# Two MLPs on one core: another order of PSUM banks for MLP 1's chunks

## What was changed

MLP 1's chunks of a half took the banks 2, 3, 0, 1 in turn; now they take 2, 0, 3, 1. The waits for a free bank are changed to fit. The down products of MLP 2's chunks 5, 6 and 7 stood behind MLP 1's chunks 0, 2 and 3; now they stand behind 1, 3 and 4.

```diff
         def first_bank(cc):
-            return hid[:, (cc + 2) % 4, :]
+            return hid[:, (2, 0, 3, 1)[cc % 4], :]
...
-            if cc < 2:
-                return g2_ready, blk * NC + done - 3 + cc
-            return num_ready, blk * NC + done - 3 + cc
+            if cc % 2 == 0:
+                return g2_ready, blk * NC + done - (3 if cc == 0 else 2)
+            return num_ready, blk * NC + done - (1 if cc == 1 else 0)
...  # ScalarE, ahead of the reciprocals of chunks 0 and 1
-                                act.wait_ge(g1_ready, n * NC + half * HALF + 4 + cc)
+                                act.wait_ge(g1_ready, n * NC + half * HALF + 3 + 2 * cc)
...  # TensorE
-                        if has2(left) and not last(n) and cc in (0, 2, 3):
-                            down2_chunk(left, left_c - LAG2 + (0, 2, 3).index(cc))
+                        if has2(left) and not last(n) and cc in (1, 3, 4):
+                            down2_chunk(left, left_c - LAG2 + (1, 3, 4).index(cc))
...
-                                pe.wait_ge(g1_ready, n * NC + half * HALF + 7 + cc)
+                                pe.wait_ge(g1_ready, n * NC + half * HALF + 6 + 2 * cc)
...
-                            pe.wait_ge(g1_ready, n * NC + HALF + 6)
+                            pe.wait_ge(g1_ready, n * NC + HALF + 7)
```

## What the kernel has to compute

```python
w = softmax(weight_gen)                       # 7 taps, 8 heads
x = einsum('bshk,bskhg->bshg', w, windows(x)) # causal window of 7 rows
h = x @ w_in1;  x = (h - tanh(h)) @ w_out1    # MLP 1
h = x @ w_in2                                 # MLP 2
P = a[0] + a[1]*h + a[2]*h**2 + a[3]*h**3
Q = 1 + abs(b[0])*abs(h) + abs(b[1])*h**2
out = (P / (Q + 1e-6)) @ w_out2
```

## The kernel as it stood

| | |
|---|---|
| median of 3 runs | 1337.93 us (1336.36 to 1338.67) |
| the profiled execution's own time | 1338.51 us |
| its span | 1336.7 us |
| TensorE (PE) busy | 1270.6 us, 95% |
| ScalarE (ACT) busy | 1205.1 us, 90% |
| VectorE (DVE) busy | 1165.5 us, 87% |
| GpSimd (POOL) busy | 976.8 us, 73% |
| granted TensorE clock | 0.996 of full |

### Profiler output for the unedited kernel

The page is one execution under the profiler, slowest core; times in us unless marked ns, Lnnn a source line. Parts: engine busy times, 40 slices in busy tenths (PEclk is TensorE's granted clock), DMA queues, the critical chain, the costliest instruction groups (busy, mean ns, idle before and its releaser), DMA issues.

```text
span 1336.7 us, 20487 instructions
## 1 busy us (share of the span) xinstructions
PE 1270.6 (95%) x6016; PEld 1069.2 (80%) x6016; DVE 1165.5 (87%) x1770; ACT 1205.1 (90%) x1940; POOL 976.8 (73%) x712
## 2 busy tenths in 40 slices
PE   1889999999999999999999999999999999999977
PEld 1678888888888888888888888888888888888865
DVE  6989988889898888988888898888988888898798
ACT  2479999999999999999999999999999999999987
POOL 5677697777878777788777879777788877745533
PEclk9989999999999999999999999999999999999999
DMA  8311000000100001010000000000010010000000
GB/s 198 88 34 34 1 22 25 12 33 2 42 0 12 33 12 33 0 45 0 12 33 12 33 0 12 32 12 33 0 45 0 12 33 12 1 1 13 1 12 13
DMA packets 12256, 31.57 MB, mean 24 GB/s; under 512 B 1220, under 2 KB 7490, under 8 KB 11712
## 3 DMA queue, kind: packets, MB, share of 16 engines
q1 hardware_dynamic: 11936, 31.19, 7.6%
q10 hardware_dynamic: 288, 0.00, 0.0%
HBM read 24.89 MB, written 6.29 MB: 23 GB/s over the span
## 4 chain that ended last, share of the span: by engine, by line
DVE 35%; issue 26%; POOL 23%; ACT 9%; PE 5%; DMA 1%; POOLq 1%; DVEq 0%; ACTq 0%; SPq 0%
POOL g_lo L272 8%; DVE work L564 7%; DVE hid L571 6%; DVE work L577 5%; DVE work L666 5%; POOL mix_sum L177 4%; POOL prod L189 4%; POOL work L287 4%; DVE work L662 4%; DVE g L613 2%; POOL mixed L173 2%; ACT L353 2%; DVE work L571 2%; ACT g_hi L317 1%; ACT work L374 1%
## 5 line engine op out<-in xcount | busy, mean ns | idle before, releaser
L272 POOL TENSOR_TENSOR g_lo<-g,g_hi 128x512 fp32r<-128x512 f32 x256 | 336.6, 1333 | 196.8 <-ACT g_hi L317 195.0
L287 POOL TENSOR_TENSOR work<-work 128x512 f32<-128x512 f32 x256 | 331.3, 1294 | 140.1 <-ACT work L374 137.3
L437 PE MATMUL acc<-down,work 128*128 128x192 f32 x2048 | 381.0, 329 | 22.4 <-DVE work L577 19.0
L437 PEld LDWEIGHTS acc<-down,work 128*128 128x128 f32 x2048 | 342.0, 190 | 63.9 <-DVE work L577 45.0
L410 PE MATMUL hid<-in_hi,up_hi 128*128 128x512 f32 x512 | 239.1, 467 | 12.2 <-DVE g L613 5.1
L613 DVE TENSOR_TENSOR g<-hid,g 128x512 f32<-128x512 f32 x256 | 173.0, 686 | 60.0 <-ACT g L346 59.0
L662 DVE TENSOR_TENSOR work<-work,hid 128x512 f32<-128x512 f32 x256 | 174.2, 680 | 57.5 <-ACT work L370 57.4
L374 ACT ACTIVATE work<-work,slope 128x512 f32<-128x512 f32 x256 | 208.0, 813 | 0.0
L317 ACT CAST g_hi<-g 128x512 fp32r<-128x512 f32 x256 | 158.3, 618 | 54.1 <-DVE g L613 50.2
L411 PE MATMUL hid<-in_lo,up_hi 128*128 128x512 f32 x512 | 204.5, 399 | 0.0
L412 PE MATMUL hid<-in_hi,up_lo 128*128 128x512 f32 x512 | 204.1, 399 | 0.0
(11 more groups left out here) (75 smaller groups left out, 2049.2 us busy)
## 6 DMA issues: line engine op xcount, KB each, us to landing
x_rows<-in_x SPq DMA_DIRECT2D x14, 960.0 KB
out<-res SPq DMA_DIRECT2D x16, 384.0 KB, 2.3
work<-in_moe_w_in SPq DMA_DIRECT2D x2, 1024.0 KB, 11.1
work<-in_moe_w_in SPq DMA_DIRECT2D x4, 512.0 KB, 14.1
taps<-in_weight_gen SPq DMA_DIRECT2D x16, 112.0 KB, 2.0
work<-in_moe_w_out SPq DMA_DIRECT2D x1, 1536.0 KB, 22.4
down<-in_moe_w_out SPq DMA_DIRECT2D x1, 1536.0 KB, 9.9
x_rows<-in_x SPq DMA_DIRECT2D x1, 768.0 KB
```

The lines of the kernel that those rows point to most:

```text
L272: nc.gpsimd.tensor_tensor(g1_lo[:, cc, :], g1[:, cc % G_SLOTS, :], g1_hi[:, cc, :].bitcast(F32), ALU.subtract).then_inc(lo1_ready, 1)
L287: nc.gpsimd.tensor_tensor(quad[:, jj % W_SLOTS, :], quad[:, jj % W_SLOTS, :], lin[:, jj % A_SLOTS, :], ALU.mult).then_inc(q_ready, 1)
L437: mm = nc.tensor.matmul(acc2[:, t // 2, t % 2 * D:(t % 2 + 1) * D], acts[:, t * P:(t + 1) * P], down2[:, c, :], start=(c == 0 and t % 2 == ...
```

## A guess before measuring

No engine's busy share bounds it; a nearly idle-free ScalarE-VectorE chain does, sometimes kept waiting by TensorE. 0.76 us x 15 blocks = 11 us, less a little: 10 us, so 1328 us, 8 in 10 between 1323 and 1336.

## Timing with the edit

The edit saved 1.4% of the run time.

The changed kernel took 1318.57 us (median of 4 runs, 1318.13 to 1320.09) beside 1337.7 us for the kernel before (median of 4 runs, 1336.36 to 1338.67): 0.9857 of its time, 95% interval 0.9844 to 0.9869. That is 19 us, nearly twice what was forecast, and outside the range. The profiled execution took 1318.13 us, its span 1316.3 us against 1336.7 us.

A forecast was written before the change was run, and what follows sets the result against it.

The forecast's parts named there:

- the prediction's sum: Second-half tanh wait over the whole run: 0.76 us a block x 15 blocks = 11 us saved.
- Only this wait is on the path: Second half of a block: only the fifth chunk's tanh wait on TensorE costs time, 0.76 us a block.
- less a little where VectorE takes over the wait: Deduction from the 11 us where ScalarE would wait for VectorE instead, leaving 10 us saved.
- The term for the tanh wait in the second half: MLP 1's fifth chunk comes some 1.5 us earlier, so its tanh wait goes: 0.76 us a block.
- the filled stall is worth nothing in the first half: First half of a block: ScalarE waits for no TensorE result there, so filling the stall gains nothing.
- The strongest way to the other side: Fifth chunk waits for the first subtraction; TensorE loses 0.2 us in each of 32 halves: 1344 us; slower given 0.09.

The follow-up runs named there:

- the four kernels with the old banks: Kernel before (1337.7 us) and it with only the products moved (1332.07 us); both again without the taps' maximum subtraction from the third block (1332.0, 1331.21 us).
- the four with the new: Kernel after (1318.57 us) and it with chunk 7's products ahead of the fifth chunk (1332.6 us); both again without the taps' maximum subtraction (1318.98, 1326.46 us).
- All eight traces: Profiles of eight kernels: before, products moved alone, stall filled alone, both; each with and without the taps' maximum subtraction; 1318.57 to 1337.7 us.

## Afterwards

### Why the prediction was wrong in size

The direction was right: the change saved time by taking waits on TensorE out of ScalarE's way. The size was not: 10 us were forecast, 19 us came (1337.7 to 1318.57 us). A block of 512 tokens went from 79.56 to 78.29 us, 1.27 us less, where 0.76 us had been put down.

The main cause of the measured gain is TensorE's order at the seam between two halves, with both of its parts together. With the second chunk of MLP 1 set into TensorE's stall and the products of MLP 2's last chunk set behind the fifth chunk of MLP 1, a block is 0.78 us shorter, measured with a VectorE instruction left out that would blur it, the subtraction of the taps' maximum, once a block (79.09 to 78.31 us). That is the gain that had been forecast. What failed is that nothing else was expected to gain. The other 0.49 us of the 1.27 us are a side effect on VectorE, and the first blocks gained besides.

The same in sums, from the first copied result to the last, 15 steps: the kernel before took 1333.0 - 172.9 = 1160.1 us. Without that VectorE instruction it took 1326.0 - 171.1 = 1154.9 us, 5.2 us less, and with the change as well 1313.3 - 169.8 = 1143.5 us, another 11.4 us less, where the prediction's sum had 11 us. The kernel after itself took 1312.6 - 169.2 = 1143.4 us. Ahead of the first result came 3.7 us. Together that is the span's 20.4 us, within rounding.

- **"Only this wait is on the path", and "less a little where VectorE takes over the wait".** This is the step that failed. "This wait" is the tanh of MLP 1's fifth chunk waiting for TensorE. VectorE was taken for a possible loss, and it gave 0.49 us a block more. Its subtraction of the taps' maximum, behind MLP 1's fifth chunk, took 1.07 us before, where it began 0.47 us into a GpSimd instruction of 1.29 us, and held back MLP 1's sixth subtraction; ScalarE waited 0.41 us for that. Once the fifth chunk came earlier, it began near the end of a GpSimd instruction and took 0.39 us. Leaving it out made the kernel before 6.8 us faster (1338.76 to 1332.0 us) and the kernel after not at all (1318.98 us). All of the 0.50 us a block that the moved products gave alone was this: without the instruction, moving them left the block at 79.08 us against 79.09 us. That the change moved the subtraction to a better place was luck; nothing in the change aims at it. That it was stretched could be seen in the trace of the kernel before, where a VectorE instruction of the same shape, the product that ends the softmax, took 0.39 us.

- **The first blocks.** Not in the sum at all. In the old order bank 0, which MLP 2's first chunk needs, held MLP 1's seventh chunk, in the new order its sixth. In the first block that has work of MLP 2, VectorE also mixes, and TensorE stood idle for 3.40 us there before, 1.33 us after, until VectorE had freed the bank. The wait was 3.39 to 3.41 us in the four kernels with the old banks and 1.32 to 1.33 us in the four with the new, whatever the products' place, so this is the banks' doing. ScalarE's first cast at the next seam came at 123.60 us before and at 121.10 us after, 2.5 us earlier. The first result was copied out at 172.9 us before and 169.2 us after, 3.7 us earlier, behind one second half that has the other gains too.

- **The term for the tanh wait in the second half.** The prediction took the whole wait of the fifth chunk's tanh on TensorE, 0.76 us a block, for the gain. It was nearly right, in part by luck. By the starts of its instructions ScalarE gained 0.69 us there: 2.54 us before and 1.85 us after from the cast ahead of the fifth tanh to the sixth tanh. The prediction did not ask what the sixth chunk would wait for; its tanh now waits 0.23 us. And both parts of the change are needed. With the products moved alone the fifth tanh waited for nothing and the sixth waited 0.92 us, and the step took 2.54 us as before: setting one up product ahead of the products changes which chunk is late, since TensorE has the same work to do before the sixth. With the stall filled alone TensorE came earlier to the products of MLP 2's last chunk, which then stood ahead of the fifth chunk, and waited 0.24 us for VectorE there; the fifth tanh still waited 0.56 us, and the step took 2.35 us. Only when TensorE is early by the filled stall does the changed order bring both chunks in time, or nearly so.

- **That the filled stall is worth nothing in the first half.** It was worth little, 0.09 us a block (39.03 to 38.94 us from the first cast of the first half to that of the second). From the seam on TensorE ran without a listed gap (636.46 to 666.63 us in the kernel before), far into MLP 2's part of the half, so a stall at the seam is still there 30 us later: ScalarE took up MLP 2's sixth chunk 0.75 us after its preceding instruction began, and 0.54 us in the kernel after. But most of these 0.21 us were not on the path, because at the next seam ScalarE waited 0.99 us for VectorE in place of 0.79 us. Filling the stall alone took 0.28 us off a block without the stretched instruction, of which 0.19 us are the tanhs of the second half. The 0.69 and 0.09 us together make the 0.78 us; that they come so near to the forecast 0.76 us is an overlooked wait and an overlooked gain cancelling.

- **The strongest way to the other side**, that TensorE would lose 0.2 us a half at the fifth chunk's wait for the first subtraction, did not happen: the subtraction ended at 669.47 us, the products ahead of the chunk began at 668.44 us and the chunk at 669.60 us.

What stretches the VectorE instruction was read from its times beside GpSimd's, and was not tried by itself: no run moved the GpSimd instruction. All eight traces fit it (last section). That its cost was on the path, and went away, is shown by the runs that leave it out.

### What to carry to other kernels

When one instruction takes longer than another of its shape in the same trace, ask what runs beside it: any change of timing elsewhere can switch such a stretch off or on, and here that was worth 0.49 us a block that nobody had planned. Two changes to an order can each be worth nothing or little and be worth much together; try them as a square of four kernels, and take out of all four whatever else changes with the timing. A wait that is the last to end on one chunk is not the gain: ask what the next chunk will wait for. And an instruction that starts earlier is not yet a gain either: follow it to the next point where its engine waits for another, and count what is left there (of 0.21 us at most 0.09 us here).

### What had not been expected of the hardware

A 128x224 subtraction on VectorE with both inputs in SBUF took 0.39 us or 1.07 us, by where in a GpSimd instruction on SBUF it began; in the case of 1.07 us it ended 0.25 us after that instruction (687.15 and 686.90 us), and the next GpSimd instruction took 1.44 us in place of 1.29 us. In the eight traces, from 320 to 1100 us, such a subtraction or product of 128x224 that began 0.46 to 0.59 us into a GpSimd instruction ended 0.24 to 0.25 us after it, each of the 36 times; the 84 that began within 0.12 us of its end, or outside one, took 0.39 to 0.40 us. The reduction ahead of it, on the same tile, took 374 to 377 ns in every trace.

The Trainium skill, "SBUF — State Buffer", section "Who interferes with whom", states that a VectorE instruction with two SBUF inputs contends with a GpSimd instruction that reads SBUF, that the port pair the two engines share is an exclusive lock, so that the order of issue decides which of them is blocked, and that a VectorE reduction never contends on this chip. The trace agrees on the first and the last by the numbers just given, and on the lock with one exception: the subtraction of the kernel after, which began 0.12 us before the GpSimd instruction ended, was not held but took its 0.39 us, and the next GpSimd instruction took 1.47 us.

In the first blocks the granted TensorE clock from 85 to 100 us was 0.77 in the kernel before and 1.00 in the kernel after. Lines of the two kernels, by stretch: length, busy time of TensorE, its weight loads, VectorE, ScalarE and GpSimd, each with its number of instructions, granted clock, DMA share, GB/s.

```profile
85.00:100.00 15.00, 11.60 (x39) 8.93 (x39) 10.18 (x13) 10.12 (x17) 12.79 (x9) 0.77 0.01 2
```

```profile
85.00:100.00 15.00, 12.40 (x53) 9.42 (x52) 12.14 (x16) 12.31 (x20) 14.45 (x10) 1.00 0.01 2
```

So TensorE ran a part of that stretch at 1.2 GHz before (granted clock 0.50 from 90 to 94 us), and all of it at 2.4 GHz after. It had stood idle for 3.40 us in that stretch before, and for 1.33 us at the same place after. The clock was 0.77 or 0.89 in the four kernels with the old banks and 1.00 in the four with the new, so a part of the gain in the first blocks may be the clock. No run separated it from the idle time.
